# Moving the normalisation of q from GpSimd (POOL) to VectorE in a fused attention and mixture kernel

## The edit

`query_norm` goes from POOL's list to VectorE's. On VectorE each call stands directly behind the `query_sum` of the same block. The first `mix_c22` waits for the last `kv_scale`, which is in VectorE's own list. `q_norm` is signalled as before.

```diff
@@ -380,13 +380,6 @@
                 nc.gpsimd.tensor_tensor(raw, raw, qmax[i % 2][:].unsqueeze(2).broadcast_to((P, TT * H, D)),
                                         ALU.subtract).then_inc(q_shifted, 1)
 
-            def query_norm(i):
-
-                ex = qb[i % QBUF][:].rearrange("p t h d -> p (t h) d")
-                pool.wait_ge(qsum_ready, i + 1)
-                nc.gpsimd.tensor_tensor(ex, ex, qrec[i % 2][:].unsqueeze(2).broadcast_to((P, TT * H, D)),
-                                        ALU.mult).then_inc(q_norm, 1)
-
             raw = stage[:].rearrange("p (a k n) -> p a k n", a=4, k=2)
             rA11, rA12, rA21, rA22 = (raw[:, i] for i in range(4))
             SUM_OF = {S1: 0, S2: 1, S3: 2, S4: 3}
@@ -520,15 +513,12 @@
             query_shift(0)
             query_shift(1)
             w3t_part_lo(4)
-            query_norm(0)
-            query_norm(1)
             w3t_part_hi(5)
             query_shift(2)
             weight_form(0, A11)
             weight_form(0, A12)
             weight_sum(0, 0)
             weight_sum(0, 2)
-            query_norm(2)
             query_shift(3)
             weight_sum(0, 1)
             weight_form(0, S2)
@@ -536,9 +526,7 @@
             weight_form(0, A22)
             weight_sum(0, 3)
             query_shift(4)
-            query_norm(3)
             weight_form(0, S4)
-            query_norm(4)
             weight_form(0, S1)
             weight_sum(1, 0)
             weight_sum(1, 2)
@@ -548,7 +536,6 @@
             weight_sum(1, 3)
             form_lo(0, T1)
             form_hi(0, T2)
-            query_norm(5)
             form_lo(1, B22)
             form_hi(2, B11)
             form_hi(2, B21)
@@ -988,6 +975,13 @@
                 dve.wait_ge(qchain, 2 * i + 2)
                 nc.vector.reciprocal(qrec[i % 2][:], qrec[i % 2][:]).then_inc(qsum_ready, 1)
 
+            def query_norm(i):
+
+                ex = qb[i % QBUF][:].rearrange("p t h d -> p (t h) d")
+                dve.wait_ge(qsum_ready, i + 1)
+                nc.vector.tensor_tensor(ex, ex, qrec[i % 2][:].unsqueeze(2).broadcast_to((P, TT * H, D)),
+                                        ALU.mult).then_inc(q_norm, 1)
+
             def key_sum(b):
 
                 dve.wait_ge(k_exp, b + 1)
@@ -1051,6 +1045,8 @@
 
                 if n:
                     dve.wait_ge(g_lo, 2 * n)
+                else:
+                    dve.wait_ge(kv_scaled, B)
                 c22_part(n + 1)
 
             def gate(n, half):
@@ -1181,8 +1177,10 @@
             w3t_part(3)
             key_max(0)
             query_sum(0)
+            query_norm(0)
             w_rows(2)
             query_sum(1)
+            query_norm(1)
             w_rows(3)
             key_max(1)
             query_max(2)
@@ -1194,17 +1192,20 @@
             key_rows(0, 3)
             w3t_part(6)
             query_sum(2)
+            query_norm(2)
             query_max(3)
             key_max(2)
             kv_scale(0)
             key_rows(1, 1)
             query_max(4)
             query_sum(3)
+            query_norm(3)
             key_sum(2)
             key_rows(1, 3)
             w_rows(6)
             w3t_part(7)
             query_sum(4)
+            query_norm(4)
             kv_scale(1)
             key_max(3)
             key_rows(2, 1)
@@ -1216,6 +1217,7 @@
             t_form(0, T2)
             form_lo(0, B11)
             query_sum(5)
+            query_norm(5)
             key_rows(3, 1)
             kv_scale(2)
             key_rows(3, 3)
```

## The program it belongs to

```python
q_s = np.exp(q - np.max(q, axis=-1, keepdims=True))
q_s = q_s / (np.sum(q_s, axis=-1, keepdims=True) + 1e-09)
k_s = np.exp(k - np.max(k, axis=2, keepdims=True))
k_s = k_s / (np.sum(k_s, axis=2, keepdims=True) + 1e-09)
kv = np.einsum('bhsd,bhse->bhde', k_s, v)
x = np.einsum('bhsd,bhde->bhse', q_s, kv)      # heads joined: 2304 x 512
h = (x @ w1) * (x @ w2) @ w3                   # d_ff 1024
x = h @ w_out                                  # first mixture, 2304 x 512
p = domain_probs / (domain_probs.sum(-1, keepdims=True) + 1e-09)
for e in range(4):                             # second mixture
    out += p[:, e:e + 1] * (np.maximum(x @ w1[e], 0.0) @ w2[e])
```

## Where the time went without the edit

| | |
|---|---|
| median of 3 runs | 1121.44 us (1121.26 to 1121.72) |
| profiled execution, its own time | 1121.16 us |
| its span in the trace | 1119.3 us |
| TensorE (PE) busy | 1110.6 us, 99% |
| VectorE (DVE) busy | 696.1 us, 62% |
| GpSimd (POOL) busy | 425.9 us, 38% |
| ScalarE (ACT) busy | 306.4 us, 27% |
| granted TensorE clock | 1.00 |

### One profiled run, no edit

How to read it: one execution, slowest core, us unless ns; L and a number is a source line. 1 busy time by engine, 2 the same in 40 slices (tenths; PEclk the granted TensorE clock), 3 DMA queues, 4 the chain that set the end, 5 groups by cost and what they waited for, 6 DMA issues and landing times.

```text
span 1119.3 us, 16901 instructions
## 1 busy us (share of the span) xinstructions
PE 1110.6 (99%) x6160; PEld 1020.5 (91%) x6160; DVE 696.1 (62%) x1086; ACT 306.4 (27%) x624; POOL 425.9 (38%) x529
## 2 busy tenths in 40 slices
PE   9999999999999999999999999999999999999998
PEld 7878999999999989998899988999889998899987
DVE  7879576767679875555555555555555555555555
ACT  4786512121223422211222112221122211122211
POOL 4985633234545553422234222342222422324210
PEclk9999999999999999999999999999999999999999
DMA  9730000000000100101001010010100101001013
GB/s 373 267 133 1 20 20 10 11 20 20 19 20 1 57 19 20 38 0 38 19 19 37 0 37 19 19 38 0 37 19 19 37 0 38 19 19 37 1 57 113
DMA packets 12606, 46.78 MB, mean 42 GB/s; under 512 B 1552, under 2 KB 1552, under 8 KB 11536
## 3 DMA queue, kind: packets, MB, share of 16 engines
q1 hardware_dynamic: 12560, 46.18, 11.4%
HBM read 41.46 MB, written 4.72 MB: 41 GB/s over the span
## 4 chain that ended last, share of the span: by engine, by line
PE 98%; DVE 1%; DMA 0%; issue 0%; POOL 0%; ACT 0%; DVEq 0%
PE bank L1349 32%; PE bank L1351 31%; PE bank L1350 31%; PE bank L1393 1%; PE bank L1419 1%; PE bank L1406 1%; PE bank L1378 1%; DMA wout_raw<-in_moe_w_out 0%; DVE whole L1099 0%; DVE xf L1027 0%; DVE xf_raw L1017 0%; DVE wout_lo L952 0%; DVE w3t_lo L942 0%; POOL wout_hi L505 0%; DVE bank L1048 0%
## 5 line engine op out<-in xcount | busy, mean ns | idle before, releaser
L1349 PE MATMUL bank<-xf,uf 128*128 128x384 f32 x966 | 324.1, 336 | 0.8 <-DVE bank L1048 0.8
L1351 PE MATMUL bank<-xf,uf 128*128 128x384 f32 x966 | 323.4, 335 | 0.0
L1350 PE MATMUL bank<-xf,uf 128*128 128x384 f32 x966 | 323.0, 334 | 0.0
L1161 DVE SCALAR_TENSOR_TENSOR acc<-bank,pg,acc 128x512 f32<-128x512 f32 x270 | 202.7, 751 | 168.9 <-PE bank L1351 168.9
L735 ACT ACTIVATE hT<-bank 128x384 fp32r<-128x384 f32 x192 | 94.2, 491 | 497.6 <-DVE bank L1132 426.7
L1351 PE MATMUL bank<-u,hT 128*128 128x512 f32 x576 | 225.1, 391 | 0.0
L1350 PE MATMUL bank<-u,hT 128*128 128x512 f32 x576 | 224.9, 391 | 0.0
L1349 PE MATMUL bank<-u,hT 128*128 128x512 f32 x576 | 224.0, 389 | 0.0
L1349 PEld LDWEIGHTS bank<-xf,uf 128*128 128x128 f32 x966 | 181.4, 188 | 4.2 <-DVE bank L1048 1.1
L1350 PEld LDWEIGHTS bank<-xf,uf 128*128 128x128 f32 x966 | 181.4, 188 | 1.9
L1351 PEld LDWEIGHTS bank<-xf,uf 128*128 128x128 f32 x966 | 181.3, 188 | 0.0
(11 more groups left out here) (116 smaller groups left out, 1244.1 us busy)
## 6 DMA issues: line engine op xcount, KB each, us to landing
stage<-in_exp_w SPq DMA_DIRECT2D x16, 512.0 KB, 3.2
u_raw<-in_exp_w SPq DMA_DIRECT2D x15, 512.0 KB, 3.2
qb<-in_q SPq DMA_DIRECT2D x6, 768.0 KB, 10.8
kT<-in_k SPq DMA_DIRECT2D x4, 1152.0 KB, 11.0
out<-acc SPq DMA_DIRECT2D x18, 256.0 KB, 2.0
stage<-in_moe_w SPq DMA_DIRECT2D x8, 512.0 KB, 3.2
vb<-in_v SPq DMA_DIRECT2D x4, 1024.0 KB, 11.8
w_stage<-in_moe_w3t SPq DMA_DIRECT2D x7, 512.0 KB, 16.6
```

The costliest lines, as they stand in the source:

```text
L1161: nc.vector.scalar_tensor_tensor(acc[:, tile, :], O_BANK[t % TT], scale, acc[:, tile, :], ALU.mult, ALU.add).then_inc(acc_added, 1)
L1349: nc.tensor.matmul(ps, w_hi_, x_hi_, start=start, stop=False, skip_group_check=onto)
L1350: nc.tensor.matmul(ps, w_hi_, x_lo_, start=False, stop=False, skip_group_check=onto)
L1351: return nc.tensor.matmul(ps, w_lo_, x_hi_, start=False, stop=stop, skip_group_check=onto)
```

## A guess before measuring

TensorE, working almost without a break from 10 us on, was taken as the bound, so late VectorE results are lost: 1.75 + 1.0 + 0.9 is 3.65 us, 1121.4 becoming about 1125.0 us, 8 times in 10 between 1121.3 and 1128.5.

## Timing with the edit

Slower: a run takes 0.56% more time than it did.

The kernel takes 1127.53 us (median of 4 runs, 1127.44 to 1127.75) against 1121.35 us for the kernel before on the same chip: 6.18 us or 0.56% slower, ratio 1.0056 with a 95% interval of 1.0043 to 1.0068. The profiled execution's span is 1125.7 us, at a granted clock of 1.00 as before; VectorE is busy 708.5 us (12.4 more) and POOL 412.5 us (13.4 less).

What follows compares the result with a forecast made beforehand.

Steps and rivals of the forecast that it cites:

- First step: Low part of w3t block 5: two multiplications ahead of it exceed 1.5 us of slack; TensorE waits about 1.5 to 2 us.
- Second and third step: Copies before the transposes at 58.38 and 81.63 us: slacks of 1.2 and 0.85 us overrun, costing about 1 and 0.9 us.
- The other way it could have come out: Prologue: lighter POOL stops slowing VectorE, pauses absorb the rest, 1121.2 us; chance within 0.2% 0.26, faster by more 0.05.

## Review

### Why the prediction was right in sign and range, and short in its sum

**The direction and the bound were right.** The forecast was 1125.0 us, slower, within 1121.3 to 1128.5, because TensorE has no pauses and every VectorE result that comes later than TensorE's order wants it is lost for good. The measured time is 1127.53 us, 6.18 us more than before. In the trace TensorE is 5.96 us late by 110 us; 0.27 us of that stood there before the first multiplication ran, and the rest arises at waits that all name VectorE. The measured time lies in the upper part of a wide range: the sum, 3.65 us, was about 2.5 us short.

**The main cause.** Six multiplications, 12.8 us in all, were put into the list of an engine that was already busy 8 to 9 us of every 10 between 20 and 70 us and on whose results TensorE hangs. With VectorE busy 9.90 us of 10 between 30 and 40 us, its low part of w3t block 5 was ready at 41.41 instead of 36.84 us, and TensorE started that block 3.12 us late; later copies of the keys and the scaling of kv added the rest. With only blocks 0 and 1 on VectorE the kernel took 1124.03 us (2.8 us slower), with only blocks 2 to 5 there 1123.56 us (2.3 us slower). The traces of the two lose 0.50 us less between them than the whole change, and that difference arises at the key copy behind block 3's multiplication. POOL's 13 us of relief brought no gain: POOL stood idle for 8.0 us in front of block 2's subtraction, waiting for VectorE's maxima.

**First step, the product of w3's block 5 (w3t): forecast 1.5 to 2 us, measured 3.12, of which 2.85 are the change's.** This is the term of the sum that was sized too small. The mechanism was right, two multiplications against 1.5 us of slack, and the price of one was right where it ran alone (an estimate of 1.75 us, measured 1.76). The first of the two took 2.96 us. The prediction had written "more where POOL's two-input operations slow it" and then put nothing of it into the sum, though POOL's list had its own subtraction for w3t block 4 exactly there. With POOL's subtraction held back until the multiplication was done, the multiplication took 1.76 us and the kernel was 5.63 us slower than before instead of 6.18. On the way TensorE already lost 0.74 us at 31.68 us, for a copy of product rows that stood behind the first multiplication; the prediction did not have that wait, but it lies in front of block 5's and does not add to it.

**Second and third step, the key copies: forecast 1.0 and 0.9 us, measured 1.04 and 1.08.** These held. The first was priced as a multiplication against 1.2 us of slack plus what was left of the first delay, and that is what the runs show: with only blocks 2 to 5 moved, without the first delay, it was 0.56 us, about what 1.75 less 1.2 gives, and with it 1.04.

**A step that was missing: the scaling of kv for batch 1.** It stands behind block 4's multiplication; TensorE lost 0.48 us there, and about 0.2 us more at the next transposes and the w product behind them. Block 4 was late on POOL's side too: its subtraction there took 4.28 us, against 2.77 before, because block 3's multiplication ran on VectorE, and VectorE then waited 0.47 us for block 4's exponentials.

**The other way it could have come out was wrong.** There a lighter POOL was to stop slowing VectorE, the pauses were to absorb the rest, and the time was to stay at 1121.2 us. VectorE's pauses did absorb part: 12.8 us of work cost TensorE 5.7 us. But the multiplications met POOL's remaining work themselves, which took 2.2 us on top of six times 1.76.

**Place alone is not the explanation.** With the multiplications of blocks 3, 4 and 5 behind the results that TensorE had waited for, three waits vanished and one of 1.74 us came at the next key copy; the kernel still took 1126.95 us. One of the moved multiplications had met a subtraction of POOL and took 3.57 us instead of 1.76 alone, which is as much as the new wait. With the subtraction for w3t block 5 given from VectorE to POOL, the wait in front of it vanished and others took its place within 4 us; the time stayed at 1127.62 us. There a wait of TensorE marked where VectorE's lateness was met, not what caused it.

**What stays open.** How much of the 6.2 us is plain amount and how much is the meeting with POOL was not separated beyond the first block, and no run shows the better order without a new meeting. That VectorE alone sets the time through the whole stretch is not shown either. With block 2's multiplication given back to POOL, VectorE came to block 3's no earlier, once the execution's earlier start is taken off, and waited 0.88 us for the keys' transfer and 0.98 us for TensorE instead. That kernel became slower, 1128.63 and 1128.92 us in the two runs at a granted clock of 1.000 (the median of all five is 1130.36, three of them at 0.998), because block 3's multiplication now began behind a subtraction of POOL and took 4.32 us instead of 2.25.

### What to carry to other kernels

Moving work from an idle-looking engine to a faster one has to be paid by the list that it joins, and costs time where that list feeds the engine that sets the end: look at the busy time of the stretch (here VectorE at 8 to 9 us of 10), not of the span (62%), and compare for each later result its end with the start that hangs on it. Reordering such a list, or lifting out the one result that is waited for, can merely move the wait: 0.45 us and nothing were won here, and in both runs a new meeting with POOL took part of the gain (1.3 and 0.86 us). Before pricing a two-input VectorE instruction at its lone duration, look at what POOL runs at that very moment, and at which of the two starts first.

### What the runs showed of the hardware

The multiplication on VectorE, which reads two inputs, and a POOL instruction that ran at the same time did not slow each other in proportion: the later one stood still until the earlier one had ended, and the recorded duration contains that standstill. After the change the first multiplication began at 27.97 us inside POOL's subtraction, whose record is:

```profile
26.90 2.41 POOL L492 TENSOR_TENSOR w3t_lo<-w_stage,w3t_hi 128x1024 fp32r<-128x1024 f32 x1 [1.03 <-ACT w3t_hi L608]
```

It ends at 29.31 us, and the multiplication ended 1.62 us later at 30.93, about its lone 1.76 us. The others of the changed kernel fit this: those of 2.10, 2.25 and 1.93 us began 0.26, 0.09 and 0.42 us into a POOL operation of 0.73 to 0.75 us and ended 1.61 to 1.62 us after it, and the two that met nothing took 1.76 us. With block 2 on POOL the subtraction ended at 61.69 us and the multiplication, begun at 58.98, ended 1.61 us later; POOL's next copy of 256 elements, a one-input operation that takes about 0.41 us elsewhere, then took 1.91 us until VectorE was through. So who starts first decides who pays: a multiplication that began 0.59 us ahead of POOL's subtraction took 2.25 us and the subtraction 4.28, and one that began 0.05 us behind it took 4.32 us and the subtraction 2.76. VectorE's reductions beside POOL's two-input operations kept their 1.74 us (the one from 55.31 us on in the changed kernel met two of them).

The Trainium skill, page "SBUF — State Buffer", section "Who interferes with whom", says that a VectorE instruction with two SBUF inputs and a GpSimd instruction that reads SBUF exclude each other for the whole instruction, that the order of issue decides who blocks, and that `tensor_reduce` does not contend on this chip. The trace agrees in all three: 2.96 and 4.32 us for the multiplication that came second, 1.91 us for POOL's copy that came second, and 1.74 us for the reductions throughout.

A shorter list can therefore make a kernel slower: five multiplications on VectorE instead of six took 1128.63 us against 1127.48 in the profiled executions, both at a granted clock of 1.00, because the engines met in the other order.
